# Keeping six transposed and split weight tiles on chip for both batches of a token-mixing stage

## The diff under test

Six buffers tokT hold the transposed and split weights of all six row tiles. Only steps 0 to 5 load, transpose and split; tiles 6 to 11 use tokT[m % 6]. The buffers lie over memory that other stages have used, so ScalarE waits before it fills some of them. u is written over x, and the output over u, and the store reads x. The mixing loop is unrolled for all engines.

```diff
@@ -118,12 +118,11 @@
     ln_x = at("ln_x", [P, 2, D], F32, XT + 79872)
 
 
-    chs = at("chs", [P, 2, KD, D], F32R, XT)
-    tok_raw = at("tok_raw", [P, 2, 2, S], F32, XT + 16384)
+    chs = at("chs", [P, 2, KD, D], F32R, XT + 4096)
+    tok_raw = at("tok_raw", [P, 2, 2, S], F32, XT + 20480)
     ch_raw = at("ch_raw", [P, KD, D], F32, XT + 32768)
-    tokT = [at("tokT0", [P, 2, 2 * ST, P], F32R, XT + 75776), at("tokT1", [P, 2, 2 * ST, P], F32R, XT + 40960)]
-    y_out = at("y_out", [P, 2, D], F32, XT + 53248)
-    u = at("u", [P, 2, D], F32, XT + 65536)
+    tok_homes = (XT + 75776, XT + 45056, XT + 57344, XT + 32768, 26112, TMP)
+    tokT = [at(f"tokT{t}", [P, 2, 2 * ST, P], F32R, home) for t, home in enumerate(tok_homes)]
     uT = at("uT", [P, 2, KD, P], F32R, XT + 69632)
 
     banks = [nc.alloc_psum_tensor(f"bank{i}", [P, 512], F32) for i in range(8)]
@@ -201,16 +200,6 @@
 
     LATE = CT
     MIX_STEPS = TT + 2
-    MIX_LOOP = range(ST + 2, TT)
-
-    def over_mix(eng, step):
-        for mix in range(MIX_LOOP[0]):
-            step(mix, mix % 2)
-        with eng.Fori(MIX_LOOP[0] // 2, MIX_LOOP[-1] // 2 + 1) as it:
-            for r in range(2):
-                step(2 * it + r, r)
-        for mix in range(MIX_LOOP[-1] + 1, MIX_STEPS):
-            step(mix, mix % 2)
 
     def ln_slot(n):
 
@@ -330,7 +319,7 @@
                 if past(m, 2):
                     sp.wait_ge(tok_turned, 4 * (m - 1))
                 for ri, w in enumerate((w_tok_r, w_tok_i)):
-                    sp.dma_start(tok_raw[:, slot, ri], w[bass.ds(m % ST * P, P), :]).then_inc(tok_in[slot], 16)
+                    sp.dma_start(tok_raw[:, slot, ri], w[m * P:(m + 1) * P, :]).then_inc(tok_in[slot], 16)
 
             sp.wait_ge(mm1_done, 2 * FT)
             load_tok(0, 0)
@@ -341,9 +330,8 @@
             sp.wait_ge(w_hi, STEPS)
             sp.wait_ge(w_lo, STEPS)
             sp.dma_start(ch_raw[:, :, :], ch_v).then_inc(ch_in, 16)
-            with sp.Fori(1, TT // 2) as it:
-                for r in range(2):
-                    load_tok(2 * it + r, r)
+            for m in range(2, ST):
+                load_tok(m, m % 2)
 
 
         @block.gpsimd
@@ -473,7 +461,7 @@
 
             def store(m, slot):
                 pool.wait_ge(out_done, m + 1)
-                pool.dma_start(out_v[bass.ds(m * P, P), :], y_out[:, slot]).then_inc(stored[slot], 16)
+                pool.dma_start(out_v[m * P:(m + 1) * P, :], x[:, m, :]).then_inc(stored[slot], 16)
 
             for mix in range(MIX_STEPS):
                 if mix < LATE:
@@ -624,16 +612,20 @@
 
             over_bodies(act, body)
 
-            def tok_high(m, slot, ri):
-
-                if past(m, 2) and ri == 0:
-                    act.wait_ge(y_done, m - 1)
-                if counted(m) and m == 1 and ri == 0:
+            def tok_high(m, ri):
+
+                if m == 1:
                     act.wait_ge(mm2_done, STEPS)
+                if m == 3:
+                    act.wait_ge(ch_lo, 1)
+                if m == 4:
+                    act.wait_ge(theta_done, TT)
+                if m == 5:
+                    act.wait_ge(z_done, TT)
                 for g in range(2):
                     act.wait_ge(tok_turned, 4 * m + 2 * ri + g + 1)
                     c = ST * ri + 3 * g
-                    act.activation(tokT[slot][:, 0, c:c + 3],
+                    act.activation(tokT[m][:, 0, c:c + 3],
                                    ps_tokT[g][:, 0:3 * P].rearrange("p (k n) -> p k n", k=3),
                                    ACT.Copy).then_inc(tok_hi, 1)
 
@@ -643,31 +635,27 @@
                     act.wait_ge(ch_done, m)
                 act.activation(uT[:, 0], ps_uT[:, :].rearrange("p (k n) -> p k n", k=KD), ACT.Copy).then_inc(uT_hi, 1)
 
-            def mix_step(mix, r):
-                more = not counted(mix) or mix < TT
-                late = counted(mix) and mix < LATE
-                if more:
-                    tok_high(mix, r, 0)
-                if late:
+            for mix in range(MIX_STEPS):
+                if mix < ST:
+                    tok_high(mix, 0)
+                if mix < LATE:
                     x2T_high(TT - LATE + mix)
-                if counted(mix) and mix == ST + 1:
+                if mix == ST + 1:
 
                     act.wait_ge(y_done, ST)
                     act.wait_ge(z_done, TT)
                     for c in range(2 * ST):
                         act.activation(zs[:, 0, c], zraw[:, c % ST, c // ST], ACT.Copy).then_inc(zs_hi, 1)
-                if more:
-                    tok_high(mix, r, 1)
-                if past(mix, 2) and not (counted(mix) and mix - 2 >= TT):
+                if mix < ST:
+                    tok_high(mix, 1)
+                if mix >= 2:
                     uT_high(mix - 2)
-                if counted(mix) and mix == 0:
+                if mix == 0:
                     act.wait_ge(ch_in, 16)
                     act.wait_ge(mm1_done, STEPS)
                     act.activation(chs[:, 0], ch_raw[:, :, :], ACT.Copy).then_inc(ch_hi, 1)
-                if late:
+                if mix < LATE:
                     trig(TT - LATE + mix)
-
-            over_mix(act, mix_step)
 
 
         @block.tensor
@@ -844,25 +832,26 @@
             def mix_tokens(m, slot, half):
 
                 if half == 0:
-                    pe.wait_ge(tok_lo, 4 * m + 4)
-                    if past(m, 2):
+                    if m < ST:
+                        pe.wait_ge(tok_lo, 4 * m + 4)
+                    if m >= 2:
                         pe.wait_ge(u_done, m - 1)
-                    if counted(m) and m == 0:
+                    if m == 0:
                         pe.wait_ge(zs_lo, 2 * ST)
                         pe.wait_ge(x2_done, TT)
                 for c in range(ST * half, ST * half + ST):
-                    if counted(m) and m == ST:
+                    if m == ST:
                         pe.wait_ge(zs_lo, 2 * ST + c + 1)
-                    mm = three(ps_y[slot][:, :], lambda a: tokT[slot][:, a, c], lambda b: zs[:, b, c],
+                    mm = three(ps_y[slot][:, :], lambda a: tokT[m % ST][:, a, c], lambda b: zs[:, b, c],
                                c == 0, c == 2 * ST - 1)
                 if half:
                     mm.then_inc(y_done, 1)
 
-            def u_turn(m, slot):
+            def u_turn(m):
                 pe.wait_ge(u_done, m + 1)
-                if past(m, 1):
+                if m >= 1:
                     pe.wait_ge(uT_lo, m)
-                turn(ps_uT, lambda k: u[:, slot, k * P:(k + 1) * P]).then_inc(u_turned, 1)
+                turn(ps_uT, lambda k: x[:, m, k * P:(k + 1) * P]).then_inc(u_turned, 1)
 
             def channels(m):
                 pe.wait_ge(uT_lo, m + 1)
@@ -874,28 +863,24 @@
                     mm = three(ps_ch[:, :], lambda a: uT[:, a, k], lambda b: chs[:, b, k], k == 0, k == KD - 1)
                 mm.then_inc(ch_done, 1)
 
-            def mix_step(mix, r):
-                more = not counted(mix) or mix < TT
-                late = counted(mix) and mix < LATE
-                mixing = past(mix, 1) and not (counted(mix) and mix - 1 >= TT)
-                if more:
-                    tok_turn(mix, r, 0)
-                if late:
+            for mix in range(MIX_STEPS):
+                mixing = 1 <= mix <= TT
+                if mix < ST:
+                    tok_turn(mix, mix % 2, 0)
+                if mix < LATE:
                     x2_turn(TT - LATE + mix, TT)
                 if mixing:
-                    mix_tokens(mix - 1, (r + 1) % 2, 0)
-                if more:
-                    tok_turn(mix, r, 1)
-                if past(mix, 2):
-                    u_turn(mix - 2, r)
-                if late:
+                    mix_tokens(mix - 1, (mix + 1) % 2, 0)
+                if mix < ST:
+                    tok_turn(mix, mix % 2, 1)
+                if mix >= 2:
+                    u_turn(mix - 2)
+                if mix < LATE:
                     theta(TT - LATE + mix)
                 if mixing:
-                    mix_tokens(mix - 1, (r + 1) % 2, 1)
-                if past(mix, 2):
+                    mix_tokens(mix - 1, (mix + 1) % 2, 1)
+                if mix >= 2:
                     channels(mix - 2)
-
-            over_mix(pe, mix_step)
 
 
         @block.vector
@@ -1065,60 +1050,52 @@
             over_bodies(dve, body, 0)
             take_sums(CHUNKS - 1)
 
-            def tok_low(m, slot, ri):
+            def tok_low(m, ri):
                 for g in range(2):
                     dve.wait_ge(tok_hi, 4 * m + 2 * ri + g + 1)
                     c = ST * ri + 3 * g
-                    dve.tensor_tensor(tokT[slot][:, 1, c:c + 3],
+                    dve.tensor_tensor(tokT[m][:, 1, c:c + 3],
                                       ps_tokT[g][:, 0:3 * P].rearrange("p (k n) -> p k n", k=3),
-                                      tokT[slot][:, 0, c:c + 3].bitcast(F32), ALU.subtract).then_inc(tok_lo, 1)
-
```

(44 more changed lines are left out.)

## The program it belongs to

```python
def _moe2_ref(x, w_theta, w_tok_r, w_tok_i, w_ch):
    theta = x @ w_theta
    cos_t, sin_t = (np.cos(theta), np.sin(theta))
    zr = x * cos_t
    zi = x * sin_t
    yr = np.einsum('ts,bsd->btd', w_tok_r, zr)
    yi = np.einsum('ts,bsd->btd', w_tok_i, zi)
    y = yr + yi
    u = x + y
    return (u + np.maximum(u @ w_ch, 0.0)).astype(np.float32)
```

## The kernel as it stood

| | before |
|---|---|
| time, median of 3 (us) | 610.4 (610.04 to 611.18) |
| span of the profiled execution (us) | 606.7 |
| PE busy | 565.0 us, 93% |
| ACT busy | 245.2 us, 40% |
| DVE busy | 241.1 us, 40% |
| POOL busy | 255.8 us, 42% |
| mean granted clock of TensorE | 0.988 |
| HBM read | 50.99 MB |

### Its profile

One profiled execution on the slowest core, in us unless ns is written; L12 is line 12 of the kernel. 1 busy time (PEld: TensorE's weight loads), 2 busy tenths in 40 slices (PEclk: granted clock), 3 DMA queues, 4 the chain that ended last, 5 costly groups with the idle time before them and its releaser, 6 DMA issues.

```text
span 606.7 us, 8850 instructions
## 1 busy us (share of the span) xinstructions
PE 565.0 (93%) x3120; PEld 471.0 (78%) x3120; DVE 241.1 (40%) x466; ACT 245.2 (40%) x491; POOL 255.8 (42%) x227
## 2 busy tenths in 40 slices
PE   3789899869999998999999999999899999899995
PEld 2688788747888886888888888888678888788884
DVE  4466676832232223433324312123554423733321
ACT  3478778734434332535344253332443221511110
POOL 7465563705565535558475484751162200000000
PEclk9999999969999998999999999999999999999999
DMA  9789792422233232232232352322111113222000
GB/s 177 138 149 172 119 218 58 118 88 85 89 104 104 70 104 69 71 104 70 70 104 71 104 174 71 103 69 71 52 53 70 69 70 103 82 76 70 35 17 36
DMA packets 86896, 55.76 MB, mean 92 GB/s; under 512 B 50768, under 2 KB 75344, under 8 KB 86480
## 3 DMA queue, kind: packets, MB, share of 16 engines
q1 hardware_dynamic: 85904, 52.18, 33.0%
q0 software_dynamic: 960, 3.15, 1.4%
HBM read 50.99 MB, written 3.15 MB: 89 GB/s over the span
## 4 chain that ended last, share of the span: by engine, by line
PE 82%; DVE 7%; ACT 6%; issue 2%; POOL 2%; ACTq 0%; DVEq 0%; POOLq 0%
PE bank L678 71%; PE bank L684 5%; ACT prob L516 2%; PE bank L696 2%; PE bank L738 1%; PE bank L725 1%; ACT kwin L508 1%; PE bank L713 1%; DVE row_neg L925 1%; ACT q_bd L497 1%; DVE q_bd L929 1%; DVE x L1044 1%; DVE row_max L920 1%; PE bank L699 1%; DVE kT L978 1%
## 5 line engine op out<-in xcount | busy, mean ns | idle before, releaser
L678 PE MATMUL bank<-xT,w1s 128*128 128x512 f32 x576 | 143.5, 399 | 4.1 <-POOL w2s L415 2.6
L678 PE MATMUL bank<-w2s,hs 128*128 128x512 f32 x576 | 139.3, 391 | 0.0
L678 PEld LDWEIGHTS bank<-xT,w1s 128*128 128x128 f32 x576 | 110.1, 193 | 28.3 <-POOL w2s L415 3.4
L678 PEld LDWEIGHTS bank<-w2s,hs 128*128 128x128 f32 x576 | 107.5, 188 | 22.7 <-DVE hs L1058 0.5
L678 PE MATMUL bank<-zs,tokT 128*128 128x512 f32 x432 | 104.1, 394 | 2.1 <-DVE zs L1108 2.1
L413 POOL TENSOR_TENSOR w1s<-w_raw,w1s 128x512 fp32r<-128x512 f32 x48 | 61.9, 1290 | 97.2 <-ACT w2s L554 97.2
L678 PEld LDWEIGHTS bank<-zs,tokT 128*128 128x128 f32 x432 | 79.6, 188 | 18.1 <-DVE tokT L1072 2.3
L612 ACT ACTIVATE hs<-bank 128x512 fp32r<-128x512 f32 x48 | 28.7, 598 | 155.6 <-PE bank L678 155.6
L1058 DVE SCALAR_TENSOR_TENSOR hs<-bank,hs 128x512 fp32r<-128x512 f32 x48 | 33.1, 690 | 137.5 <-ACT hs L612 137.5
L415 POOL TENSOR_TENSOR w2s<-w_raw,w2s 128x512 fp32r<-128x512 f32 x48 | 61.9, 1289 | 0.0
L636 ACT ACTIVATE tokT<-bank 128x384 fp32r<-128x384 f32 x48 | 21.2, 488 | 88.9 <-PE bank L684 88.9
(11 more groups left out here) (92 smaller groups left out, 689.6 us busy)
## 6 DMA issues: line engine op xcount, KB each, us to landing
w_raw<-in_moe_w_ch SPq DMA_DIRECT2D x96, 256.0 KB, 2.9
tok_raw<-in_moe_w_tok_r SPq DMA_DIRECT2D x12, 384.0 KB, 3.2
tok_raw<-in_moe_w_tok_i SPq DMA_DIRECT2D x12, 384.0 KB, 3.8
k_nat<-in_k SPq DMA_DIRECT2D x8, 384.0 KB, 4.6
q_nat<-in_q SPq DMA_DIRECT2D x16, 192.0 KB, 5.3
vblk<-in_v SPq DMA_DIRECT2D x4, 768.0 KB, 6.7
out<-y_out POOLq DMA_DIRECT2D x12, 256.0 KB, 2.3
vwin<-in_v SPq DMA_DIRECT2D x16, 176.0 KB
```

What stands on the lines that cost most here:

```text
L678: mm = pe.matmul(dst, lhs(a), rhs(b), start=first and i == 0, stop=last and i == 2)
```

## A guess before measuring

The prediction took TensorE to bound the kernel in the second batch of the token mixing. Its terms, 7.86 - 0.66 + 1.24 = 8.4 us of gain, gave 602.0 us, with a range of 600.8 to 604.0.

## Measured

Run time went down by 1.5%.

| | before | after |
|---|---|---|
| time, median (us) | 610.53 (610.04 to 611.18, 4 runs) | 600.41 (598.79 to 604.09, 4 runs) |
| span of the profiled execution (us) | 606.7 | 599.4 |
| mean granted clock in it | 0.988 | 0.984 |
| PE busy (us) | 565.0 | 560.4 |
| HBM read (MB) | 50.99 | 46.27 |

The ratio is 0.9849 with a 95% interval of 0.9812 to 0.9885: the whole interval lies under 1, so the kernel became faster, by 10.1 us in the medians. The ratio is worth 9.2 us of 610.53 us, and its interval 7.0 to 11.5 us.

What follows compares the result with a forecast made beforehand.

Steps and rivals of the forecast that it cites:

- Twelve transposes less in each of six steps: Second batch of the token mixing: removed weight transposes lie on TensorE's path, 1.31 us a step, 7.86 us over six steps.
- 1.24 us at the change of batch: At the change of batch: split of zs and first mixing matmul come earlier, 1.24 us replacing one 0.66 us term.
- The sum, 8.4 us: Total gain claimed for the second batch of the token mixing: 7.86 - 0.66 + 1.24 = 8.4 us.
- Nothing for the evictions, splits, loads and waits elsewhere: Last six mixing steps: this work runs beside TensorE, so removing it gains nothing more, except at the change of batch.
- Nothing for the in-place storage, the unrolled loop and the new waits: Mixing: new waits look back some 10 us, in-place waits end a step ahead; nothing added for them or the loop.
- The way to slower: Last six mixing steps: granted clock falls to 0.8, adding 17 us, for about 619 us; chance of slower 0.02.

## Afterwards

### Why the prediction was right

The main cause of the measured gain is that TensorE no longer transposes the token weights for the second batch. TensorE sets the pace of the mixing, and apart from the change of batch its chain had no gap there. With these transposes alone put back into the changed kernel, the mixing stretch grew by 7.31 of the 8.53 us that the change had taken from it. The mixing stretch is the part of the trace from TensorE's last gap in the first mixing steps to the end of the last store's issue: 160.48 us before and 151.95 us after. A step is the work of one tile of 128 output rows.

- **Twelve transposes less in each of six steps, 1.31 us a step.** The prediction took it from the chain: a group of six costs 0.66 us alone, and a group of ten costs 0.65 us more than one of four. Measured: the step went from 12.69 to 11.36 us, 1.33 us less. The price per transpose is 0.11 us, as TensorE pays it in a row, and not the 272 ns (median) that the record of one lasts. The Trainium skill, in "TensorE: Matmul & The Clock Gate", section "Part 4: PE-mode transpose", gives about 275 ns for one in a kernel's context. The trace agrees with it as the length of a record (270 to 332 ns, median 272, for the 144 fp32 transposes of token weights before), but as a price it fails: an estimate from that figure would be 72 x 0.275 = 19.8 us, over twice the whole gain.
- **1.24 us at the change of batch, in place of one of those groups.** The prediction read from the timeline that between VectorE's last addition and the split of zs that TensorE waits for lay only the splits of the weight tile. Its lines give 521.77 - 520.61 = 1.16 us for the split, and its text says 1.2 us; the 1.24 us of its sum comes out only with the 0.61 and 0.14 us that lie in the chain between the start of this split and the first matmul: 522.60 - (520.61 + 0.75). The size holds, but the reading is incomplete: between the two, VectorE also sat idle for 0.22 us (520.61 to 520.83), because these splits wait for ScalarE's eviction, and that one for three of TensorE's transposes. Measured: from the last channel matmul to the first mixing matmul of the new batch went 2.72 us before (519.88 to 522.60) and 1.46 us after, 1.26 us less. With evictions and splits alone put back, 0.92 us of it returned. The other 0.3 us is read from the chain, where the three transposes stand ahead of the first eviction with 0.34 us; with the transposes alone put back, nobody waited for them and the 1.46 us stayed. With transposes, evictions, splits, loads and two weight buffers all put back, the three transposes stood there again and the wait was 2.71 us. No run put back transposes and evictions without the loads.
- **The sum, 8.4 us, against 8.53 us** in the stretch. From the measured pieces it is 8.6 us: five whole steps of 1.33, one group of 0.65 in the step of the change of batch, and 1.26 for the change of batch itself.
- **Nothing for the evictions, splits, loads and waits elsewhere.** Evictions and splits alone put back cost nothing in the other steps (11.36 us a step). The loads, 4.72 MB less read, were not put back alone, but the step lengths leave nothing for them to have saved.
- **Nothing for the in-place storage, the unrolled loop and the new waits.** With two weight buffers again, and u, the output and the loop as in the change, the kernel took 609.79 us against 609.57, ratio 0.999 (0.9957 to 1.0022), and its mixing stretch was 160.51 against 160.48 us. That run leaves out the new waits on theta, on the last z and on the channel weights. For them the trace after shows that ScalarE's evictions in those steps were released by TensorE's transposes, not by these waits.
- **The way to slower, a fall of the clock to 0.8 in the shorter steps,** did not happen. The granted clock of the whole stretch was 1.00, that is 2.4 GHz, before and after; TensorE was busy for 155.44 of 160.48 us before and 147.49 of 151.95 us after, 97% in both.
- **Predicted 602.0 us, measured 600.4 us.** The difference is spread, as far as the runs can tell. Run again on another occasion, the changed kernel took 601.5 us, 8.0 us under the kernel before, and both ratios, 0.9849 and 0.9852, have intervals that hold the 0.986 that a gain of 8.5 us gives. In the six profiled executions, in which the work ahead of the mixing is the same, the mixing stretch began anywhere from 441.0 to 445.2 us. It repeats far better: 151.95 and 151.93 us in two executions of the changed kernel, 160.48 us before and 160.51 us with the two weight buffers put back.

### What to carry to other kernels

Where the chain is one engine without gaps, price removed work by what it adds to the chain (here the difference between a group of ten and one of four), not by the busy time of its records, and give nothing for what ran beside it. Then look for the one place where the chain leaves that engine: there the side work does count, and here the weight tile's transposes, eviction and splits, which stood ahead of the split of zs, held 1.3 us. When a stage that the change does not touch varies by several us, compare the stretch of the trace that it does touch.

### What the runs showed that was not expected

- What runs ahead of the mixing varies from run to run by nearly as much as the change gained: 23 runs of the unchanged kernel on one chip lay between 607.1 and 615.1 us. The mean granted clock goes with it: 0.991 at 607.09 us, 0.986 at 608.97 us, 0.978 at 615.06 us. The six profiles show two places. The first matmuls of the feed-forward layer began between 128.14 and 131.35 us, so 3.2 us of difference arise up to there, in the attention stage and the layer norm behind it. From there to the start of the mixing stretch went 312.8 to 312.9 us in four of them, but 314.0 us in the changed kernel run again and 313.7 us with evictions and splits put back. In these two the clock granted from 432.5 to 438 us was 0.69, where the others had 1.00.
- In four of the six profiles one stretch of 20 us of the attention stage was granted 0.91, and 1.00 in the other two. These are the windows from 60 to 80 us of the kernel before and of the changed kernel run again (columns as above):

```profile
60.00:80.00 20.00, 18.24 (x196) 16.41 (x196) 14.19 (x38) 14.79 (x38) 9.18 (x9) 1.00 0.82 139
```

```profile
60.00:80.00 20.00, 18.69 (x178) 16.87 (x177) 13.28 (x35) 14.34 (x37) 9.07 (x9) 0.91 0.72 136
```

  What makes the clock fall in these places was not tried.
- The time of a run is longer than its span by about 2.1 us in the kernel before and 1.8 us in the changed one (608.97 against 606.9, 598.21 against 596.4). Those 0.3 us are outside the trace and unexplained.
